# Keys of chunked attention loaded once per tile, read as overlapping columns, with the memory keys as a matmul of their own

## The edit

Keys are laid out once per tile: per head pair 160 columns, 152 keys (128 and the halo of 24) and the 8 memory keys, in place of 4 x 64 columns. A score matmul of a chunk reads 56 of the 152 columns, from 32 x chunk on, and writes 2 x 56 columns. The 8 memory keys are scored by one more matmul per head pair, with all 128 queries as weights and 2 x 8 moving columns. The score layout in PSUM and all that reads it are the same, as are the value windows.

```diff
 Q_COLS = PAIRS * P
-K_COLS = PAIRS * CPT * KEYS
+TILE_KEYS = P + HALO
+K_ROW = TILE_KEYS + MEM
+K_COLS = PAIRS * K_ROW
...
+        def keys_of(g, at, n):
+            return qk_in[g % NBUF].rearrange("p (h c) -> p h c", h=2)[:, :, at:at + n]
+
         def k_of(g, r, c):
-            at = KEYS * (CPT * r + c)
-            return qk_in[g % NBUF].rearrange("p (h c) -> p h c", h=2)[:, :, at:at + KEYS]
+            return keys_of(g, K_ROW * r + CHUNK * c, WIN)
+
+        def mem_k_of(g, r):
+            return keys_of(g, K_ROW * r + TILE_KEYS, MEM)
...
                 for r in range(PAIRS):
+                    pair = scores[g % 2][:, 2 * r:2 * r + 2, :]
                     for c in range(CPT):
-                        done = nc.tensor.matmul(psS[g % 2][CHUNK * c:CHUNK * c + CHUNK, 2 * KEYS * r:2 * KEYS * r + 2 * KEYS],
-                                                q_of(g, r, c), k_of(g, r, c), start=True, stop=True)
+                        nc.tensor.matmul(pair[CHUNK * c:CHUNK * c + CHUNK, :, 0:WIN], q_of(g, r, c), k_of(g, r, c), start=True, stop=True)
+                    at = K_COLS + P * r
+                    done = nc.tensor.matmul(pair[:, :, WIN:KEYS], qk_in[g % NBUF][:, at:at + P], mem_k_of(g, r), start=True, stop=True)
                 done.then_inc(scored, 1)
...
-    k_w = np.stack([np.concatenate([k_pad[:, :, CHUNK * n:CHUNK * n + WIN], mem_k], axis=2) for n in range(n_chunks)], axis=2)
-    k_w = k_w.reshape(BATCH, PAIRS, 2, TPB, CPT, KEYS, HD).transpose(0, 3, 2, 6, 1, 4, 5).reshape(N_TILES, 2, HD, K_COLS)
+    k_w = np.stack([np.concatenate([k_pad[:, :, P * t:P * t + TILE_KEYS], mem_k], axis=2) for t in range(TPB)], axis=2)
+    k_w = k_w.reshape(BATCH, PAIRS, 2, TPB, K_ROW, HD).transpose(0, 3, 2, 5, 1, 4).reshape(N_TILES, 2, HD, K_COLS)
```

## The program it belongs to

```python
B, H, S, D = q.shape                     # 4, 8, 768, 64
chunk, left_ctx, right_ctx = (32, 16, 8)
for c in range(S // chunk):
    c_start = c * chunk
    c_end = c_start + chunk
    l_start = max(0, c_start - left_ctx)
    r_end = min(S, c_end + right_ctx)
    q_c = q[:, :, c_start:c_end]
    k_full = np.concatenate([mem_k, k[:, :, l_start:r_end]], axis=2)   # 8 memory keys
    v_full = np.concatenate([mem_v, v[:, :, l_start:r_end]], axis=2)
    scores = scale * np.matmul(q_c, k_full.transpose(0, 1, 3, 2))
    scores = scores - np.max(scores, axis=-1, keepdims=True)
    a = np.exp(scores)
    a = a / (np.sum(a, axis=-1, keepdims=True) + 1e-09)
    out[:, :, c_start:c_end] = np.matmul(a, v_full)
x = out.transpose(0, 2, 1, 3).reshape(B * S, H * D)    # 3072 x 512
x = moe(x)                               # gate 512x8, experts 512x1024 and 1024x512
return moe2(x)                           # 512x2048, ELU, 2048x512
```

## The kernel as it stood

| | |
|---|---|
| median of 3 runs | 1063.08 us (1061.63 to 1064.17) |
| the profiled execution's own time | 1058.07 us |
| its span | 1056.3 us |
| TensorE matmul busy | 988.2 us, 94% |
| VectorE, ScalarE, GpSimd busy | 466.1, 259.3, 175.5 us |
| TensorE's granted clock over the span | 0.978 |
| score matmuls, 768 instructions | 8.3 to 113.8 us from the span's start |
| query and key loads | 48 of 384 KB, median 5.5 us from issue to landing |
| value loads | 48 of 260 KB, 4.9 us |

### Its profile

How to read it: one execution, slowest core, us unless ns; L and a number is a source line. 1 busy time by engine, 2 the same in 40 slices (tenths; PEclk the granted TensorE clock), 3 DMA queues, 4 the chain that set the end, 5 groups by cost and what they waited for, 6 DMA issues and landing times.

```text
span 1056.3 us, 16496 instructions
## 1 busy us (share of the span) xinstructions
PE 988.2 (94%) x5904; PEld 809.6 (77%) x5905; DVE 466.1 (44%) x844; ACT 259.3 (25%) x405; POOL 175.5 (17%) x122
## 2 busy tenths in 40 slices
PE   5988677999999999996899999999999999999995
PEld 4877555788888888885688888888888888888884
DVE  5765564422222322224754545454454545445442
ACT  2433331222222222222122223222222222222220
POOL 3022225600064640003700100010010001001001
PEclk9999878999999999999999999999999999999998
DMA  7999837411143341111201101010110101001001
GB/s 258 334 339 322 295 102 218 163 49 40 40 129 120 98 141 40 42 68 52 88 1 40 40 1 41 1 40 1 41 40 0 40 0 40 0 0 40 1 1 40
DMA packets 29773, 88.26 MB, mean 84 GB/s; under 512 B 4512, under 2 KB 4512, under 8 KB 29728
## 3 DMA queue, kind: packets, MB, share of 16 engines
q1 hardware_dynamic: 16432, 49.27, 14.0%
q0 software_dynamic: 8736, 31.49, 8.7%
q10 hardware_dynamic: 4560, 6.88, 1.7%
HBM read 66.08 MB, written 21.54 MB: 83 GB/s over the span
## 4 chain that ended last, share of the span: by engine, by line
PE 83%; DMA 6%; DVE 5%; SPq 2%; issue 2%; ACT 2%; POOL 1%; ACTq 0%; DVEq 0%; POOLq 0%
PE duo L759 8%; PE duo L760 8%; PE duo L761 8%; PE duo L639 4%; PE duo L640 4%; PE duo L641 4%; PE solo L655 4%; PE solo L657 4%; PE solo L656 4%; PE solo L767 4%; PE duo L769 4%; PE duo L767 4%; PE duo L768 4%; PE solo L769 4%; PE solo L768 4%; DMA W_plain<-in_qk 3%
## 5 line engine op out<-in xcount | busy, mean ns | idle before, releaser
L759 PE MATMUL duo<-mem_r,W 128*128 128x512 f32 x384 | 154.4, 402 | 6.3 <-DVE mem L1258 6.3
L760 PE MATMUL duo<-mem_r,W 128*128 128x512 f32 x384 | 152.3, 397 | 0.0
L761 PE MATMUL duo<-mem_r,W 128*128 128x512 f32 x384 | 151.6, 395 | 0.0
L928 ACT ACTIVATE mem<-mem 128x512 f32<-128x512 f32 x96 | 60.7, 632 | 292.6 <-DVE mem L1253 292.6
L1253 DVE TENSOR_SCALAR mem<-duo 128x512 f32<-128x512 f32 x96 | 66.4, 691 | 132.2 <-PE duo L761 131.5
L510 POOL DMA_INDIRECT out<-staging,mem x24 | 23.4, 974 | 503.6 <-DVE staging L1244 499.0
L1260 DVE TENSOR_TENSOR mem_r<-mem,mem_r 128x512 fp32r<-128x512 f32 x96 | 69.0, 719 | 66.9 <-ACT mem_r L930 66.9
L639 PE MATMUL duo<-W,mem_r 128*128 (+1 forms) x208 | 86.9, 418 | 5.9 <-DVE mem_r L1092 3.5
L930 ACT ACTIVATE mem_r<-mem 128x512 fp32r<-128x512 f32 x96 | 60.6, 632 | 127.9 <-DVE mem L1258 127.9
L759 PEld LDWEIGHTS duo<-mem_r,W 128*128 128x128 f32 x384 | 72.7, 189 | 24.1 <-issue 7.9
L842 ACT ACTIVATE mem<-duo 128x512 f32<-128x512 f32 x52 | 31.1, 598 | 234.2 <-PE duo L641 234.2
(11 more groups left out here) (185 smaller groups left out, 1559.9 us busy)
## 6 DMA issues: line engine op xcount, KB each, us to landing
W_plain<-in_qk SPq DMA_DIRECT2D x48, 384.0 KB, 5.5
W_plain<-in_v SPq DMA_DIRECT2D x48, 260.0 KB, 4.9
staging<-in_moe_w POOLq DMA_DIRECT2D x8, 1024.0 KB, 6.9
mem<-xs SPq DMA_DIRECT2D x27, 257.0 KB, 2.7
ys<-mem ACTq DMA_DIRECT2D x26, 256.5 KB, 3.7
mem<-ys SPq DMA_DIRECT2D x6, 1026.0 KB, 5.4
staging<-in_moe_w_in POOLq DMA_DIRECT2D x4, 1024.0 KB, 6.5
staging<-in_moe_w_out POOLq DMA_DIRECT2D x4, 1024.0 KB, 6.3
```

Of the source, the lines that this page charges most:

```text
L759: nc.tensor.matmul(psA[f % 2], w_in_at(0, kk, f), gxh[j][:, kk, :], start=(kk == 0), stop=False)
L760: nc.tensor.matmul(psA[f % 2], w_in_at(0, kk, f), gxl[j][:, kk, :], start=False, stop=False)
L761: done = nc.tensor.matmul(psA[f % 2], w_in_at(1, kk, f), gxh[j][:, kk, :], start=False, stop=(kk == KD - 1))
```

## Timing with the edit

The edit cost 1.5% of the run time.

The changed kernel took 1078.62 us in the median of four runs (1077.52 to 1080.53), the kernel before 1062.88 us (1061.63 to 1064.17). The ratio is 1.015, with a 95% interval of 1.013 to 1.0169: slower by 15.7 us. The profiled execution of the changed kernel took 1077.52 us with a span of 1075.8 us.

A forecast was written before the change was run, and what follows sets the result against it. Attention was held bound by TensorE's pace and, close by, waits for keys. A tile of 4.85 us against 4.58 us gives +6 us over 22 tiles, less 2 us at the start: 1067.5 us, range 1058 to 1077 us.

The forecast's parts named there:

- which limits lie close together: Attention of 24 tiles: TensorE's pace of 3.72 us a tile unstalled, and key transfers keeping DMA engines over 0.9 busy.
- The sum: Attention tile: 3.72 - 0.11 + 1.24 = 4.85 us, 0.27 us over the present average; +6 us over 22 tiles.
- 0.31 us for a pair of memory passes: Scores of a tile: full-width passes broken up in pairs cost what the count's pair took; four make 1.24 us.
- a "should": Scores: if each entry into a full-width pass also shows 0.15 us, a tile takes 5.3 us, +14 us in all.
- an unstalled tile against an average one: Attention: the new tile of 4.85 us set against the present average of 4.58 us, 0.27 us more a tile.
- the gain at the start: Start of attention: smaller first loads and their zeroing end about 2 us earlier.
- The way to the other side: Attention: full-width passes pack like the gate's, 4.40 us a tile, time 1057 us; chance of faster by over 0.2%: 0.23.

## Afterwards

### Why the direction was right and the size was too small

**The main cause.** The change makes TensorE's scores of a tile take 2.51 us in place of 1.02 us, and TensorE is what the attention waits for once the loads are smaller. The memory matmul, with all 128 queries as weights, stands between groups of score matmuls with 32 queries as weights, and each change between the two widths costs about 0.12 us, as the next two times give it. With the memory matmuls of a tile moved behind its score matmuls, the same passes took 1.80 us, and the kernel 1071.1 us in place of 1078.6 us. With them split into 32-query matmuls, four times as many, they took 1.11 us and the kernel 1064.6 us, equal to the kernel before (1063.6 us beside it). So what is lost is not the work but the form in which it is put between the others: 0.71 us a tile for six changes of width, and 0.7 us more for full-width passes at all in place of narrow ones. In the changed kernel the weight load of a memory matmul starts only after 0.19 us in which nothing is loaded, 17.4 us in the stage; with the memory matmuls of a tile together that is 4.3 us. The Trainium skill, "TensorEngine Tiling (Array Packing)", section "Key Properties", says that changing the tiling mode, as opposed to the tile, drains TensorE. The traces agree with it, though they don't show the draining itself: a pair of full-width passes between narrow groups takes 0.33 us, and the eight narrow ones after it 0.33 us in place of 0.19 us.

**Right: which limits lie close together, and that TensorE would become the one.** The prediction held that a tile goes at 3.72 us where nothing stalls and at 4.58 us on average because of waits for keys, and that smaller loads remove most of those waits while TensorE's work grows. In the changed kernel, TensorE waits for keys 0.8 us in the whole stage, where it waited 9.6 us. It held too that what follows the attention moves along, and that takes 923.0 us in place of 922.3 us. One reading was short: it gave 8.54 us as the longest of these transfers on the chain of waits, which has one of 10.27 us at 84.44 us, and TensorE's own longest wait for keys was 3.8 us. The sum doesn't use it.

**The first step that failed: 0.31 us for a pair of memory passes.** The sum put the new tile at 4.85 us with this price, 1.24 us for four pairs. It was taken from the pair of passes that counts tokens, at tile 23, which stands between outputs and scores and took 0.31 us from its first pass to the next score pass. This leaves out the change of width in front of the pair. Measured, the four pairs and what they do to the passes around them add 2.51 - (1.02 - 0.11) = 1.60 us, 0.40 us a pair, in place of 1.24 us. The prediction had the missing piece, the 0.15 us by which 32 score passes before the transposes exceed their 0.87 us, and set it aside as a "should". With it the tile was put at 5.3 us and the time at +14 us; the tile measured 5.21 us. The difference is 0.36 us a tile, 7.9 us over 22 tiles.

**The second step that failed: an unstalled tile against an average one.** The sum took the new tile without any stall, 4.85 us, and compared it with the old average, 4.58 us. That average holds more than waits for keys: the first tiles, whose passes take twice as long; small routing matmuls at a few tiles. Those stayed. The changed kernel's average is 5.57 us, 0.36 us over its unstalled 5.21 us, 7.8 us over 22 tiles. Of these, 4.7 us are tiles 1 and 2 (7.78 and 7.33 us long), 1.9 us four tiles with routing matmuls, and 0.95 us the tile that waited for keys.

The two steps together are 15.7 us, and with the 5.9 us that the sum had for the 22 tiles they give the 21.6 us that these tiles grew by. From there to the 19.5 us between the profiles, the gain at the start takes 0.95 us off, where the prediction had 2 us; the way from tile 23's first score pass to the expert layer's first item takes 1.9 us off (19.2 us in place of 21.1 us), which the prediction didn't have; and what follows adds 0.7 us. The medians differ by 15.7 us only, since the profiled execution of the kernel before lay 4.8 us under its median; that 15.7 us is also the size of the two steps is chance.

**Half of the gain at the start was there.** The prediction took 2 us off for smaller first loads. TensorE's first score pass did start earlier, at 6.89 us in place of 8.32 us. But tile 0's scores then took until 11.19 us, 4.30 us, where they had taken 1.94 us and been followed by a wait for keys until 12.14 us. Of 1.4 us, 0.95 us was left by tile 1.

**The way to the other side didn't happen.** It had the full-width passes pack as the gate's eight do, 0.79 us on the chain of waits. They do so only if they stand together. With the memory matmuls of a tile moved behind its score matmuls, the eight took 0.92 us from their first pass to the next group's, where the gate's take 0.89 us when counted in that way, and even that kernel was slower than the one before, with a ratio of 1.0064 (1.0039 to 1.0089). With the new loads and no memory matmuls the kernel took 1056.4 us against 1063.6 us. So 7 us is about what the loads bring, and a form of the memory scores that costs more than that loses.

**What stays open.** The kernel that scores the memory keys with 32-query matmuls has an unstalled tile of 3.84 us, 0.12 us over the kernel before, and yet an average of 5.00 us against 4.58 us. Waits for keys (5.9 us), unexplained issue gaps (7.2 us) and two stretches at half clock are seen in its trace; which of them leads to which was not tried. It was not tried either whether the changed kernel would stay at half clock if a transfer came late, as the kernel with the same matmuls over the old loads did after a wait of 1.67 us.

### What to carry to other kernels

When several narrow matmuls run side by side in TensorE, count a full-width matmul between them not by its passes alone but also by the two changes of width around it, here 0.24 us together against 0.19 us for a whole group of eight narrow passes; give it the narrow shape, even at four times the instructions (0.06 us for eight such passes, an unstalled tile of 3.84 us in place of 5.21 us), or at least put all of them together. Then see what limits the stage next: here that form was no faster than the kernel before (1064.6 us against 1063.6 us), for TensorE ran into waits again. When a stage has two limits close together, compare like with like: the unstalled tile of the new form with the unstalled tile of the old, and then say separately which part of the gap to the average will go. Fewer bytes in as many packets saved less than in proportion here: 9.6% fewer bytes took 5.2% less of the engines' time.

### What the runs showed of the hardware that was not expected

- TensorE can show as busy throughout and stay at half clock. With the new matmuls over the old loads, a single wait of 1.67 us for keys was followed by a granted clock of 0.50 (1.2 GHz) from 84 us until after 190 us, and its runs took 1098.7 to 1124.4 us. In the kernel before, a wait of 2.06 us for keys at 64.7 us was followed by 0.57 in one stretch of 4 us and 1.00 in the next. The alternating widths alone don't explain long stretches at half clock: the kernel that scores the memory keys with 32-query matmuls has no such change within its scores, and after a wait of 3.5 us its clock read 0.50 from 100 to 108 us. Why one kernel comes back and the other doesn't was not shown.
- A short wait on a loaded stage can cost more than its length: with the memory matmuls of a tile moved behind its score matmuls, 2.08 us without keys were followed by 8 us at 0.50, in which a tile took 8.5 us (70.48 to 78.98 us) in place of 4.5 us.
- The granted clock reads 1.00 in the first 20 us of all these kernels, yet passes there take twice their later time (on the chain of waits, 32 score passes 1.94 us in place of 0.87 us in the kernel before; a group of eight score passes and a pair of memory passes some 0.53 us each in place of 0.33 us in the changed kernel). The durations, not the column, tell of this part.
- Overlapping 64-column windows as the moving side cost TensorE nothing: 0.99 us for a tile's scores against 1.02 us from windows of their own.
